# Attention units: two value groups held over to the next unit, and the single tile's step reordered

### What does this kernel compute?

```python
# q, k, v: (4, 8, 576, 64), about 0.1 * randn; tau = 0.02
scores = scale * np.matmul(q, k.transpose(0, 1, 3, 2))
thresh = np.max(scores, axis=-1, keepdims=True) - tau
scores = np.where(scores >= thresh, scores, -1000000000.0)
scores = scores - np.max(scores, axis=-1, keepdims=True)
attn = np.exp(scores)
attn = attn / (np.sum(attn, axis=-1, keepdims=True) + 1e-09)
return np.matmul(attn, v)
# then x = _moe_ref(x) over 8 experts, and _moe2_ref(x) over 4
```

### What does the change do?

Of each unit, the second value group of step 2 runs with step 3's first, and the second of step 3 with step 4's first; with them the value matmuls in the five steps, which were 20, 10, 20, 20, 20 for i = 0 to 4, become 20, 20, 20, 20, 10. Outputs are copied with the matching strides. The last step's probabilities get a buffer of their own, `pf`. In the single tile's step ScalarE takes the next queries ahead of the pair blocks and outputs, and VectorE takes the next tails ahead of the maximum.

```diff
--- before.py
+++ after.py
@@ -44,6 +44,7 @@
 TAIL = SEQ - 4 * P
 QR, KR, TR = 0, 4, 8
 FULL = MID
+HELD = FULL - 2
 STEPS = MID + 1
 US = 2 * STEPS
 UT = 2 * QT
@@ -178,6 +179,7 @@
             ex = [sb(f"ex{i}", [P, SEQ]) for i in range(2)]
             pr = [sb(f"pr{i}", [P, 2 * SEQ]) for i in range(2)]
             pt = [sb(f"pt{i}", [P, 9, P]) for i in range(2)]
+            pf = sb("pf", [P, 9, P])
             ov = [sb(f"ov{i}", [P, QT, DH + 1]) for i in range(2)]
             den = [sb(f"den{i}", [P, QT]) for i in range(2)]
             rec = [sb(f"rec{i}", [P, QT]) for i in range(2)]
@@ -354,6 +356,10 @@
 
             return (0, SEQ) if j % 2 == 0 else (SEQ, 0)
 
+        def pt_of(j):
+
+            return pf if j % STEPS == FULL else pt[j % STEPS % 2]
+
         def own_blocks(j, t):
 
             return 5 * (t ^ (j % 2)) if tiles_in(j) == 2 else 0
@@ -876,24 +882,34 @@
             pe.wait_ge(s_t0, 32)
             prep(front[:, 1, :], 0, TR, 1).then_inc(s_tt, 1)
 
+            def groups_of(j):
+
+                b = j // STEPS
+                lo0, lo1 = ([(kb, 6 * a + kb) for kb in range(4)] + [(8, 6 * a + 4)] for a in range(2))
+                hi0, hi1 = ([(8, 6 * a + 5)] + [(4 + kb, 6 * a + kb) for kb in range(4)] for a in range(2))
+                if j % STEPS == FULL:
+                    return [(lo0, lo1)]
+                return [(lo0, lo0), (hi1, hi1)] if j % 2 == 0 else [(hi0, hi0), (lo1, lo1)]
+
+            def value_group(j, c, to, slot):
+
+                halves = groups_of(j)[c]
+                for n in range(5):
+                    for half in range(2):
+                        lo = half * HALF
+                        p, v = halves[half][n]
+                        last = pe.matmul(ob(to, slot, lo, lo + HALF), pt_of(j)[:, p, half_at(p, lo):half_at(p, lo) + HALF], vv[j // STEPS][:, v, :],
+                                         start=n == 0, stop=n == 4)
+                return last
+
             def values(j, to):
 
-                bp, i, _ = at(j)
-                lo0, lo1 = ([(kb, 6 * b + kb) for kb in range(4)] + [(8, 6 * b + 4)] for b in range(2))
-                hi0, hi1 = ([(8, 6 * b + 5)] + [(4 + kb, 6 * b + kb) for kb in range(4)] for b in range(2))
-                if i == FULL:
-                    groups = [(0, (lo0, lo1))]
-                elif j % 2 == 0:
-                    groups = [(0, (lo0, lo0)), (1, (hi1, hi1))]
-                else:
-                    groups = [(0, (hi0, hi0)), (1, (lo1, lo1))]
-                for c, halves in groups:
-                    for n in range(5):
-                        for half in range(2):
-                            lo = half * HALF
-                            p, v = halves[half][n]
-                            last = pe.matmul(ob(to, c, lo, lo + HALF), pt[j % 2][:, p, half_at(p, lo):half_at(p, lo) + HALF], vv[bp][:, v, :],
-                                             start=n == 0, stop=n == 4)
+                i = j % STEPS
+                if i > HELD:
+                    value_group(j - 1, 1, to, 1)
+                last = value_group(j, 0, to, 0)
+                if i < HELD:
+                    last = value_group(j, 1, to, 1)
                 return last
 
             def scores(h, j, zero_h, last):
@@ -1415,40 +1431,41 @@
 
             def pair_blocks(j, n):
 
-                act.copy(pt[j % 2][:, 8, :].rearrange("p (c m) -> p c m", c=2), blks(n)).then_inc(s_blk, 1)
+                act.copy(pt_of(j)[:, 8, :].rearrange("p (c m) -> p c m", c=2), blks(n)).then_inc(s_blk, 1)
 
             def outputs(h, j, src):
 
                 bp, i, _ = at(j)
                 if i == 0 and not (isinstance(h, int) and h == 0):
                     act.wait_ge(s_norm, 3 * (2 * h + bp - 1))
-                if i == FULL:
-                    act.copy(ov[bp][:, MID, :], ob(src, 0)).then_inc(s_ov, 1)
+                if i == HELD:
+                    act.copy(ov[bp][:, i, :], ob(src, 0)).then_inc(s_ov, 1)
                 else:
-                    act.copy(ov[bp][:, i:i + STEPS + 1:STEPS, :], src[:, O0:O0 + 2 * (DH + 1)].rearrange("p (c d) -> p c d", c=2)).then_inc(s_ov, 1)
+                    step = STEPS if i < HELD else STEPS - 1
+                    act.copy(ov[bp][:, i:i + step + 1:step, :], src[:, O0:O0 + 2 * (DH + 1)].rearrange("p (c d) -> p c d", c=2)).then_inc(s_ov, 1)
 
             def evacuate(j, n, t):
 
                 to = own_turned(j, t)
-                return act.copy(pt[j % 2][:, to:to + 4, half_of(0)], in_blocks(turned(n, t, 0, to)))
+                return act.copy(pt_of(j)[:, to:to + 4, half_of(0)], in_blocks(turned(n, t, 0, to)))
 
             def evacuate_high(j):
 
                 k = 4 * tiles_in(j)
-                return act.copy(pt[j % 2][:, 0:k, half_of(1)], in_blocks(TURN[:, 0:k * HALF]))
+                return act.copy(pt_of(j)[:, 0:k, half_of(1)], in_blocks(TURN[:, 0:k * HALF]))
 
             def step(h, j, zero_h, last=False):
                 n = US * h + j
                 bp, i, x = at(j)
                 done = UT * h + x
                 act.wait_ge(s_scores, done + tiles_in(j))
+                if i == FULL and not (last and bp == 1):
+                    act.wait_ge(s_tt, 2 * h + bp + 2)
+                    queries(1 - bp, j)
                 if not (zero_h and j < 2):
                     pair_blocks((j - 2) % US, j)
                 if not (zero_h and j < 3):
                     outputs(h if j >= 3 else h - 1, (j - 3) % US, near(j))
-                if i == FULL and not (last and bp == 1):
-                    act.wait_ge(s_tt, 2 * h + bp + 2)
-                    queries(1 - bp, j)
                 turning_keys = i == 0 and not (zero_h and j == 0) and not (last and bp == 1)
                 if not (zero_h and j < 1):
                     act.wait_ge(s_tb, n)
@@ -1768,6 +1785,10 @@
                 n = US * h + j
                 bp, i, x = at(j)
                 done = UT * h + x
+                if i == FULL and not (last and bp == 1):
+                    dve.wait_ge(s_tt, 2 * h + bp + 2)
+                    dve.wait_ge(s_qd, 2 * h + bp + 2)
+                    tails(1 - bp, j)
                 for t in range(tiles_in(j)):
                     dve.wait_ge(s_scores, done + t + 1)
                     if t == tiles_in(j) - 1 and not (zero_h and j < 2):
@@ -1778,10 +1799,6 @@
                     dve.tensor_reduce(nmax[:, x + t:x + t + 1], whole(j, t), AX.X, ALU.max, negate=True).then_inc(s_nmax, 1)
                 if i == 2 and not (zero_h and bp == 0):
                     divisors(h if bp == 1 else h - 1, 1 - bp)
-                if i == FULL and not (last and bp == 1):
-                    dve.wait_ge(s_tt, 2 * h + bp + 2)
-                    dve.wait_ge(s_qd, 2 * h + bp + 2)
-                    tails(1 - bp, j)
                 for t in range(tiles_in(j)):
                     dve.wait_ge(s_thr, done + t + 1)
                     if t == 0 and not (zero_h and j < 2):
```

### What does the profiler show before the change?

How to read it: one execution, slowest core, us unless ns; L and a number is a source line. 1 busy time by engine, 2 the same in 40 slices (tenths; PEclk the granted TensorE clock), 3 DMA queues, 4 the chain that set the end, 5 groups by cost and what they waited for, 6 DMA issues and landing times.

```text
span 1353.2 us, 30119 instructions
## 1 busy us (share of the span) xinstructions
PE 1338.0 (99%) x11096; PEld 1173.0 (87%) x11096; DVE 978.6 (72%) x1483; ACT 689.8 (51%) x1273; POOL 181.5 (13%) x330
## 2 busy tenths in 40 slices
PE   8999999999999999999999999999999999999999
PEld 6777777778888888899899898989898989989897
DVE  7888888857777877898584848766575788475662
ACT  7888888846666666564241426233232444142330
POOL 3222222222222122511000000200000020000000
PEclk9999999989999999999999999999999999999999
DMA  4333333129988899823111121413121231122111
GB/s 98 78 74 72 72 72 72 35 68 364 314 280 276 278 301 302 290 79 110 63 63 62 62 82 59 160 44 119 42 88 62 78 110 63 62 63 77 46 63 47
DMA packets 170312, 160.72 MB, mean 119 GB/s; under 512 B 89824, under 2 KB 122944, under 8 KB 170240
## 3 DMA queue, kind: packets, MB, share of 16 engines
q1 hardware_dynamic: 163216, 140.65, 33.3%
q0 software_dynamic: 5824, 18.83, 3.9%
q10 hardware_dynamic: 1200, 0.26, 0.1%
HBM read 143.58 MB, written 16.12 MB: 118 GB/s over the span
## 4 chain that ended last, share of the span: by engine, by line
PE 94%; DVE 3%; ACT 1%; issue 1%; DMA 0%; POOL 0%; DVEq 0%; ACTq 0%; POOLq 0%
PE front L1327 6%; PE front L1326 6%; PE front L1325 6%; PE back L1255 6%; PE back L1257 6%; PE back L1256 6%; PE back L895 6%; PE front L1196 3%; PE front L1197 3%; PE front L1195 3%; PE back L1326 3%; PE back L1327 3%; PE back L1325 3%; PE front L922 3%; PE front L1257 2%; PE front L1255 2%
## 5 line engine op out<-in xcount | busy, mean ns | idle before, releaser
L1255 PE MATMUL back<-x2h,w1h 128*128 128x384 f32 x480 | 160.8, 335 | 0.2 <-DVE two L2093 0.2
L1257 PE MATMUL back<-x2h,w1l 128*128 128x384 f32 x480 | 160.6, 334 | 0.0
L1256 PE MATMUL back<-x2l,w1h 128*128 128x384 f32 x480 | 160.5, 334 | 0.0
L1327 PE MATMUL front<-dn_h,h2l 128*128 128x512 f32 x368 | 143.6, 390 | 0.0
L1326 PE MATMUL front<-dn_l,h2h 128*128 128x512 f32 x368 | 143.5, 390 | 0.0
L1325 PE MATMUL front<-dn_h,h2h 128*128 128x512 f32 x368 | 143.4, 390 | 0.0
L1653 ACT COPY one<-front 128x384 f32<-128x384 f32 x48 | 22.6, 470 | 206.8 <-PE front L1257 206.8
L850 POOL DMA_INDIRECT out<-rows,out_i x15 | 20.0, 1333 | 698.2 <-DVE rows L2085 696.3
L895 PE MATMUL back<-vv,pt 128*64 128x65 f32 x2860 | 100.8, 224 | 0.1
L1968 DVE TENSOR_TENSOR w1l<-w1r,w1h 128x1024 fp32r<-128x1024 f32 x84 | 97.5, 1216 | 0.0
L1588 ACT CAST w1h<-w1r 128x1024 fp32r<-128x1024 f32 x84 | 82.3, 1048 | 27.0 <-DVE w1r L1958 27.0
(11 more groups left out here) (321 smaller groups left out, 3682.1 us busy)
## 6 DMA issues: line engine op xcount, KB each, us to landing
early<-in_moe_w SPq DMA_DIRECT2D x64, 512.0 KB, 5.9
ring<-in_moe_w SPq DMA_DIRECT2D x64, 512.0 KB, 6.2
w1r<-in_moe_w SPq DMA_DIRECT2D x48, 512.0 KB, 3.7
dn_r<-in_moe_w SPq DMA_DIRECT2D x48, 512.0 KB, 5.3
tokens_x<-x_nat SPq DMA_DIRECT2D x16, 288.0 KB, 4.4
vv<-in_v SPq DMA_DIRECT2D x32, 128.0 KB, 2.3
raw<-in_k SPq DMA_DIRECT2D x30, 128.0 KB, 2.7
raw<-in_q SPq DMA_DIRECT2D x30, 128.0 KB, 2.6
```

The lines of the kernel that those rows point to most:

```text
L1255: pe.matmul(to[:, 0:CH], w1h[:, w, kk, fs], x2h[:, x, kk, :], start=start and kk == 0, stop=False, skip_group_check=not start)
L1256: pe.matmul(to[:, 0:CH], w1h[:, w, kk, fs], x2l[:, x, kk, :], start=False, stop=False, skip_group_check=not start)
L1257: last = pe.matmul(to[:, 0:CH], w1l[:, w, kk, fs], x2h[:, x, kk, :], start=False, stop=kk == 1, skip_group_check=not start)
L1327: last = pe.matmul(to, h2l[:, f, ts], w2_block(dn_h, f), start=False, stop=n == KF - 1)
```

### How long did it take before?

| what | us |
|---|---|
| time, median of 3 (lowest to highest) | 1355.97 (1354.82 to 1358.17) |
| profiled execution, its own time | 1354.95 |
| its span in the trace | 1353.2 |
| TensorE matmuls busy over the span | 1338.0 (99%) |
| VectorE / ScalarE busy over the span | 978.6 (72%) / 689.8 (51%) |
| granted TensorE clock, mean | 0.996 |
| one single tile's step, 150.85 to 154.35: length, TensorE / VectorE / ScalarE busy | 3.50, 3.50 / 2.55 / 3.24 |
| the next unit's first step, 154.35 to 157.49 | 3.14, 3.14 / 2.36 / 2.32 |
| its second step, 157.49 to 160.70 | 3.21, 3.21 / 2.97 / 2.97 |
| its third step, 160.70 to 164.05 | 3.35, 3.08 / 3.29 / 2.98 |
| its fourth step, 164.05 to 167.32 | 3.27, 3.27 / 3.06 / 2.91 |
| pair blocks' copy and outputs' copy in the single tile's step, ScalarE | 152.12 to 152.39 and 152.28 to 152.56 |
| next tails in it, three copies on VectorE | 153.38 to 153.92 |

### What was expected?

TensorE was taken to run gapless through the single tile's step, VectorE and ScalarE to pace the others at about 3.2 us each. 1356 us plus 12 us of delay and some 1 us for the rest gave 1369 us, range 1360 to 1376 us.

### Did it help?

New time over old: 1.0154, so slower.

The changed kernel takes 1376.13 us (median of 4, 1375.58 to 1378.0) against 1356.4 us for the one before (median of 4, 1354.82 to 1358.17): a ratio of 1.0154, 95% interval 1.0141 to 1.0166. It is slower by about 20 us. Its profiled execution took 1376.65 us, with a span of 1374.9 us against 1353.2 us, at nearly the same mean granted TensorE clock (0.995 against 0.996).

The account below looks back on a forecast made before the run.

Parts of the forecast that it names:

- the queries' copy gains nothing by standing first: Single tile's step, ScalarE: the copy already started at 152.58 us, right behind the transposes that feed it.
- the maximum moves by 1.10 us: Single tile's step, VectorE: behind the tails, the maximum starts near 153.76 us instead of 152.66 us.
- 0.31 us of the delay is swallowed: Before the next scores' second part: last turned copy has 0.31 us to spare, so the scores come 0.8 us later.
- TensorE bounds the single tile's step: Single tile's step: TensorE runs without a gap through it; the held value groups take 0.66 us from it there.
- its way to the other side: Slack swallows the maximum's delay, TensorE alone sets the step, half or more of 0.66 us comes off: about 1349 us.
- the fuller second step costs little: Next unit's second step: 0.66 us more TensorE work there, put at 0 to 0.2 us.
- its main term: Next unit's first scores: their second part waits for the last turned copy, 0.8 us later; 12 us over fifteen units.

### Why the direction was right and the size too small

**The main cause.** The change is slower because the reorderings start the single tile's maximum 1.24 us later in each of fifteen units, and everything behind it follows at nearly the same distance. Taking the queries first on ScalarE and the tails first on VectorE, with nothing else changed, took 1375.3 us against 1355.23 us (ratio 1.0138); with the orders put back and only the value groups held over it was 1357.18 us (1.0013). The full change measured 1.0154, about what the two give together.

**That the queries' copy gains nothing by standing first** was right. Its input comes from TensorE's transposes, and before the change it already started 0.49 us after the last masked product's record ended (152.09 to 152.58); afterwards it was 0.56 us (146.38 to 146.94). The place in the queue was not its limit. What stood behind it, the outputs' copy, and what waited for it, the tails, only got the maximum behind them as well.

**That the maximum moves by 1.10 us** was a little low: it moves by 1.24 us. The prediction let the tails start when the queries' copy ended and be on their way 0.1 us earlier than before, which gave 1.18 us from the start of that copy to the maximum; it is 1.25 us, and the copy itself starts 0.07 us later.

**Where the prediction failed: that 0.31 us of the delay is swallowed.** It compared the end of the last turned copy before the change, 154.95 us, with the place of the second part of the next scores in the chain, 155.26 us, and took the difference for slack, so that 1.10 us became 0.8 us. There was none. In the step that the prediction read, that matmul starts 0.15 us after the copy's end, and it starts 0.14 to 0.15 us after it also where the trace shows TensorE idle until the copy. The timeline of the kernel before, where the copy ran from 154.56 to 154.95 us:

```profile
155.10 0.39 PE L935 MATMUL front<-kt,qt 64*128 64x192 f32 x1
...
155.68 0.76 DVE L1778 TENSOR_REDUCE nmax<-front 128x1 f32<-128x576 f32 x1 [0.57 <-PE back L936]
```

In the changed kernel it is 150.47 and 150.61 us, after TensorE had been idle for 0.98 us; with only the held groups it is 155.65 and 155.79 us. The chain lays pieces end to end, and put the matmul behind its predecessor's record, which overlaps it by 0.16 us. From the single tile's maximum to the next unit's first it is 3.02 us in both kernels: this stretch was set by the maximum, the exponential and the turned copies already, and TensorE's work only ran beside it. Fifteen times 0.31 us are 4.7 us, and fifteen times the 0.14 us by which the maximum's delay was too low are 2.1 us: together 6.8 us, close to the 7.1 us between the forecast and the measured time.

Five of the fifteen units look different, and lead to the same end. These are the ones from which the loop goes on to a new pass of its own. There the kernel before has 0.30 us between the copy's end, 138.43 us, and the matmul:

```profile
138.04 0.39 ACT L1433 COPY pt<-back 128x256 f32<-128x256 f32 x1
...
138.73 0.32 PE L935 MATMUL front<-kt,qt 64*128 64x192 f32 x1
```

This isn't slack either: with the two reorderings alone the same gap was 0.30 us again (151.46 to 151.76 us), after TensorE had been idle for 0.57 us, so the whole delay came through. In every kernel with ten value matmuls fewer in this step it was 0.13 to 0.15 us in these units, which makes the step 0.08 us shorter; what takes the other 0.15 us is not shown.

**That TensorE bounds the single tile's step.** The prediction began with a TensorE without a gap there, and its way to the other side rested on that: 0.66 us fewer should free up to that much. The row of busy time, 3.50 of 3.50 us, does look so. But with that value group left out of the kernel before, and nothing put elsewhere, the time stayed at 1355.61 us against 1355.68 us (0.999 to 1.0012). Of the 0.66 us, 0.42 us (6.3 us in fifteen places) turned into a wait for the tails ahead of the next scores, and the little that these start earlier is lost at their second part, which the last turned copy holds. The tails were close behind TensorE before: they ended at 153.92 us, the next scores start 0.38 us after the tails' end where they wait for them (154.63 to 155.01 us with only the held groups), so they would have been let go at 154.30 us, and TensorE's own work let them start at 154.35 us. With chains this even, shortening one is worth next to nothing: 0.06 to 0.14 us in the five steps ahead of a new pass of the loop, and nothing in the ones between. By the Trainium skill, "Perfetto Trace Analysis", section "Tensor Engine Instruction (MATMUL, LD_WEIGHTS)", a matmul's reported end is an estimate from the instruction's size and the SBUF delay, and is not observed. No run here shows a matmul's true end. What the runs show is that the busy share of 100% didn't tell whether work could be removed with gain, and that the run with less work did.

**That the fuller second step costs little** was right: it went from 3.20 to 3.29 us, 1.0 us over all fifteen units. Not foreseen was that fewer value matmuls in the single tile's step give back 0.6 us in all, in the steps ahead of a new pass of the loop. With the value groups alone the two nearly balance.

**The sum.** 15 * 1.24 us for the maximum, 1.0 us for the second step and 0.6 us back are 19.0 us in the traces; the medians are 19.7 us apart. The forecast had 13 us, 1369 us where 1376.13 us was measured, just outside its range. The mechanism, the delayed maximum, was right, and its main term was sized 0.44 us too small (0.8 against 1.24 us), mostly through a slack that isn't there.

**Which of the two reorderings it is.** Either alone suffices. With the queries first and the maximum ahead of the tails, the kernel took 1373.42 us: the maximum waits for the outputs' copy, which stands behind the queries, and is 1.08 us late. With the tails first and ScalarE in its old order it took 1374.48 us: the maximum stands behind tails that wait for the queries' copy, 1.17 us late. They are two routes by which the same copy comes before the maximum, so they don't add up. The Trainium skill, "TensorE: Matmul & The Clock Gate", section "Architectural detail: the array is 16× 32×32, not 1× 128×128", calls the queues of ScalarE and VectorE strict FIFOs. The trace agrees: with only the tails ahead of the maximum, the scores and the outputs' copy, which are what the maximum waits for, were done by 162.19 us, but VectorE stood idle for 1.29 us until the queries' copy let the tails start, and the maximum began behind them at 163.47 us. In the kernel before it began 0.10 us after the outputs' copy.

### What carries over to other kernels?

Ahead of moving an operation up an in-order queue, look at what it waits for: if its input lands late, it starts no earlier and holds back all that it has overtaken, here an operation at the head of the step's longest chain. Slack is the distance from the releasing operation's end to the released one's start in the timeline, less the handover seen elsewhere in the trace; a chain view that lays overlapping matmuls end to end can show slack where there is none. An engine that is busy for a whole step need not bound it: compare the distance between two repeated operations of the other engines, and if the case matters, leave the work out once and time it.

### What did the runs show of the hardware?

The handover from ScalarE's last turned copy to the TensorE matmul that waits for it took 0.13 to 0.17 us in most units inside the loop, whether TensorE had been idle for 0.98 us or was busy up to the matmul. In the single tile's steps from which the loop goes on to a new pass, and only with 20 value matmuls in the step, it was 0.27 to 0.36 us, both with TensorE busy and after it had been idle for 0.57 us. The handover from VectorE's last tail to the matmul that waits for it took longer: 0.35 to 0.38 us in most units inside the loop (154.63 to 155.01 us with only the held groups).

The distance between the single tile's maximum and the next unit's first was 3.02 or 3.03 us in the kernel before, in the changed one, with only the held groups and with the group left out, where the next unit lies in the same pass of the loop, although TensorE's records covered the whole step in the first and left gaps in the other three. Where the next unit begins a new pass it was mostly 3.10 us in the kernel before and 3.02 us in the other three.

The granted clock can differ at the start of the same work: from 10 to 12 us it was 0.50 in the changed kernel's profiled run and 1.00 in that of the kernel before, and the first unit's first step took 4.70 us against 3.29 us.
